# Block means by separate matmuls, later weight splits and a reordered second FFN in a fused attention and two-FFN kernel

## The edit

There are four parts. The block means of batch 0 are made as one tile of 32 rows by 512 columns on partitions 96 to 119, one chunk at a time among the early pairs, and the eight early pairs weigh them by two further matmuls each, into the same PSUM sums; the copies by DMA under the early window rows go. Loads of pair values move ahead of SyncE's wait for batch 1's maxima, and that wait and the loads of chunks 14 and 15 move one pair later. Weight splits in FFN 1 come one step later. In FFN 2 the order of VectorE at entry and end, the steps of the last weight splits, the order of the last second product, and the engine that copies the third bank of the result differ.

```diff
-    AHEAD = 2
+    AHEAD = 3
-    FILL = (0, 4, 3, 3)
+    FILL = (0, 5, 1)
+    MEANS = {2: (0,), 3: (1, 2), 4: (3, 4), 5: (5,)}
...
 # SyncE
-                if j == FIRST + 4:
+                load_v(j)
+                if j == FIRST + 5:
                     sp.wait_ge(ksum_done, B * NP)
                     sp.wait_ge(vsum_mm, B)
                     load_w(14)
                     load_w(15)
-                load_v(j)
...
 # GpSimd; ScalarE's win_hi_part likewise
-                if n + EARLY_CHUNKS < C:
-                    split_in(n + EARLY_CHUNKS)
-                    split_out(n + EARLY_CHUNKS)
+                if EARLY_CHUNKS <= n + AHEAD < C:
+                    split_in(n + AHEAD)
+                    split_out(n + AHEAD)
...
-                if n == STEPS + 2:
+                if n == STEPS + 5:
                     split_in(2 * C - 1)
-                if STEPS + 2 <= n < STEPS + 3 + LAG1:
-                    split_out(2 * C - 3 - LAG1 + n - STEPS)
+                if n - STEPS in (7, 9, 11):
+                    split_out(2 * C - 3 + (n - STEPS - 7) // 2)
...
 # TensorE: batch 0's means, 24 matmuls of 128 columns become 6 of 512
+                last = nc.tensor.matmul(vsum_bank(0), average[:, c, :],
+                                        v_rows[0][c // (VC // 2)][:, c % (VC // 2), :],
+                                        start=(c == 0), stop=(c == VC - 1))
...
 # weigh_values(j), j < FIRST
-                    pe.wait_ge(vsum_in[PAIR[j][1]], 16)
+                    pe.wait_ge(vsum_sb, 1)
...
+                    for h in range(2):
+                        nc.tensor.matmul(o_bank(j)[h * D:(h + 1) * D].rearrange("r u c -> r (u c)"),
+                                         vsum[0][WIN:KC, p * P + h * D:p * P + (h + 1) * D],
+                                         pt[WIN:KC, 2 * h * P:2 * (h + 1) * P], start=True, stop=False)
+                    for i in range(NB):
+                        u, e = i // 2, i % 2
+                        for h in range(2):
+                            cols = (2 * h + u) * P + e * QB
+                            last = nc.tensor.matmul(o_bank(j)[h * D:(h + 1) * D, u, e * QB:(e + 1) * QB],
+                                                    v_tile(j)[0:WIN, i, h * D:(h + 1) * D],
+                                                    pt[0:WIN, cols:cols + QB], start=False, stop=(i == NB - 1))
...
 # the last second product: low parts follow one bank behind, not two
-                    for d in range(4 + AHEAD):
+                    for d in range(4 + 1):
...
 # ScalarE
-            def spread_vsum():
-
-                act.wait_ge(vsum_sb, 1)
-                for p in range(NP):
-                    act.dma_start(v_early[WIN:KC, 2 * p:2 * p + 2].rearrange("r j i d -> r (j i) d"),
-                                  vsum_part(0, p, 2 * NB)).then_inc(vsum_in[p], 16)
...
-                for d in range(4):
+                for d in (0, 1, 3) if done == LAST else range(4):
...
-                if i == 4:
+                if i == 5:
                     copy_vsum(0)
-                    spread_vsum()
...
-                if m == 2:
+                if m == 5:
                     win_hi_part(2 * C - 1)
-                if 2 <= m < 3 + LAG1:
-                    wout_hi_part(2 * C - 3 - LAG1 + m)
+                if m in (7, 9, 11):
+                    wout_hi_part(2 * C - 3 + (m - 7) // 2)
...
 # VectorE
-                if n < 2:
-                    normalise(FIRST + n)
+                if n == 0:
+                    normalise(FIRST)
+                    normalise(FIRST + 1)
...
-            for n in range(STEPS, 2 * STEPS + 1):
-                m = n - STEPS
-                if m < STEPS:
... (square of step n)
-                if n == LAST - 1:
-                    clamp(LAST)
-                if m >= 1:
... (finish of step n - 1)
-                if m == LAG1 - 1:
-                    x2_lo_part(NT - 1, range(4))
-                if n < LAST - 1:
-                    clamp(n + 1)
+            square(STEPS)
+            clamp(STEPS + 1)
+            square(STEPS + 1)
+            finish(STEPS)
+            clamp(STEPS + 2)
+            x2_lo_part(NT - 1, range(4))
+            finish(STEPS + 1)
+            for n in range(STEPS + 2, 2 * STEPS):
+                square(n)
+                if n > STEPS + 2:
+                    finish(n - 1)
+                if n < LAST:
+                    clamp(n + 1)
+            finish(LAST)
...
+            dve.wait_ge(y_mm, 4 * LAST + 3)
+            nc.vector.tensor_scalar(result[NT - 1][2][:], y_bank[2], 1.0, None, ALU.mult).then_inc(third_copied, 1)
```

More of the change, by code:

```diff
@@ L128, in attention_ffn @@
         ksum = place("ksum", [P, B, NP, NS])[0]
-        vsum = [place(f"vsum{b}", [P, P])[0] for b in range(B)]
+        vsum = [place("vsum0", [P, DM])[0], place("vsum1", [P, P])[0]]
         q_ring = [place(f"q_ring{i}", [P, NB, QB])[0] for i in range(2)]
@@ L134, in attention_ffn @@
         negmax = place("negmax", [P, 3, NB])[0]
-        total = place("total", [P, 3, NB])[0]
+        total = place("total", [P, 3, NB, 2])[0]
         rtotal = place("rtotal", [P, 3, NB])[0]
@@ L207, in vsum_bank @@
         def vsum_bank(b):
-            return ps[:, 5 if b == 0 else 3, 0:P]
+            return ps[WIN:P, 5, 0:DM] if b == 0 else ps[:, 3, 0:P]
         def h_bank(n):
@@ L237, in attention_ffn @@
         warm_set = sem("warm_set")
+        total_set = sem("total_set")
         consts = sem("consts")
@@ L243, in attention_ffn @@
         keys_ready = sem("keys_ready")
-        vsum_in = [sem(f"vsum_in{p}") for p in range(NP)]
         scores_mm = sem("scores_mm")
@@ L278, in attention_ffn, with vsum_part @@
         y_copied = sem("y_copied")
+        third_copied = sem("third_copied")
         y_stored = [sem(f"y_stored{i}") for i in range(4)]
         block = ctx.enter_context(nc.Block())
-        def vsum_part(b, p, copies):
-            return vsum[b][p * BLOCK:p * BLOCK + NS, :].unsqueeze(1).broadcast_to([NS, copies, P])
+        def vsum_part(b, p):
+            return vsum[0][WIN:KC, p * P:(p + 1) * P] if b == 0 else vsum[1][p * BLOCK:p * BLOCK + NS, :]
         @block.sync
@@ L315, in load_v @@
                 sp.wait_ge(vsum_sb, b + 1)
-                sp.dma_start(v_ring[j % 2][WIN:KC, :, :], vsum_part(b, p, NB)).then_inc(vw_in[j % 2], 16)
+                sp.dma_start(v_ring[j % 2][WIN:KC, :, :], vsum_part(b, p).unsqueeze(1).broadcast_to([NS, NB, P])).then_inc(vw_in[j % 2], 16)
             def load_w_in(m):
@@ L401, in _ @@
                 for tb in range(4):
-                    sp.wait_ge(y_copied, 4 * t + tb + 1)
+                    if t == NT - 1 and tb == 2:
+                        sp.wait_ge(third_copied, 1)
+                    else:
+                        sp.wait_ge(y_copied, 4 * t + min(tb, 2) + 1 if t == NT - 1 else 4 * t + tb + 1)
                     r0 = t * T + tb * P
@@ L526, in _, with sum_values, sum_values_by_pair @@
                     split_out(C + n - MIX - LAG1 - 1)
-                if n == STEPS + 2:
+                if n == STEPS + 5:
                     split_in(2 * C - 1)
-                if STEPS + 2 <= n < STEPS + 3 + LAG1:
-                    split_out(2 * C - 3 - LAG1 + n - STEPS)
+                if n - STEPS in (7, 9, 11):
+                    split_out(2 * C - 3 + (n - STEPS - 7) // 2)
         @block.tensor
         def _(pe):
-            def sum_values(b):
-                pe.wait_ge(consts, 2)
+            def sum_values(c):
+                if c == 0:
+                    pe.wait_ge(consts, 2)
+                if c % (VC // 2) == 0:
+                    pe.wait_ge(vrow_in[c // (VC // 2)], 16)
+                last = nc.tensor.matmul(vsum_bank(0), average[:, c, :],
+                                        v_rows[0][c // (VC // 2)][:, c % (VC // 2), :],
+                                        start=(c == 0), stop=(c == VC - 1))
+                if c == VC - 1:
+                    last.then_inc(vsum_mm, 1)
+            def sum_values_by_pair():
                 for c in range(VC):
                     if c % (VC // 2) == 0:
-                        pe.wait_ge(vrow_in[c // (VC // 2)], 16 * (b + 1))
+                        pe.wait_ge(vrow_in[c // (VC // 2)], 32)
                     for p in range(NP):
-                        last = nc.tensor.matmul(vsum_bank(b)[p * BLOCK:(p + 1) * BLOCK, :], average[:, c, :],
-                                                v_rows[b][c // (VC // 2)][:, c % (VC // 2), p * P:(p + 1) * P],
+                        last = nc.tensor.matmul(vsum_bank(1)[p * BLOCK:(p + 1) * BLOCK, :], average[:, c, :],
+                                                v_rows[1][c // (VC // 2)][:, c % (VC // 2), p * P:(p + 1) * P],
                                                 start=(c == 0), stop=(c == VC - 1))
@@ L584, in weigh_values @@
                     pe.wait_ge(v_in[j], 16)
-                    pe.wait_ge(vsum_in[PAIR[j][1]], 16)
+                    pe.wait_ge(vsum_sb, 1)
```

(51 more changed lines are left out.)

## What the kernel has to compute

```python
B, H, S, D = 2, 8, 768, 64          # block 32, window 16
k_sum = k.reshape(B, H, 24, 32, D).max(axis=3)
v_sum = v.reshape(B, H, 24, 32, D).mean(axis=3)
scores_l = where(|pos_q - pos_k| < 16, q @ k.T / 8, -1e9)
scores_s = q @ k_sum.T / 8 + log(32)
a = softmax(concat([scores_l, scores_s], axis=-1))     # its sum gets 1e-9 added
x = (a @ concat([v, v_sum], axis=2)) -> 1536 tokens x 512
h = x @ w_in1;  x = (h * cos(h)) @ w_out1              # d_ff = 2048
h = x @ w_in2;  out = (h * tanh(softplus(h))) @ w_out2
```

## The kernel as it stood

| Quantity | Value |
|---|---|
| median of three runs | 633.48 us |
| the profiled execution, its own time | 635.26 us |
| its span | 633.4 us |
| PE busy | 600.8 us (95%) |
| DVE, ACT, POOL busy | 466.9, 319.8, 243.5 us |
| mean granted TensorE clock | 0.978 of full |
| DMA | 39.10 MB, 62 GB/s over the span |
| first-product matmul at L621, mean of one | 394 ns |

### One profiled run, no edit

How to read it: one execution, slowest core, us unless ns; L and a number is a source line. 1 busy time by engine, 2 the same in 40 slices (tenths; PEclk the granted TensorE clock), 3 DMA queues, 4 the chain that set the end, 5 groups by cost and what they waited for, 6 DMA issues and landing times.

```text
span 633.4 us, 8978 instructions
## 1 busy us (share of the span) xinstructions
PE 600.8 (95%) x3304; PEld 478.1 (75%) x3304; DVE 466.9 (74%) x838; ACT 319.8 (50%) x629; POOL 243.5 (38%) x230
## 2 busy tenths in 40 slices
PE   7487998999999999999999989999999999999995
PEld 6365776777777777888877767888888888888874
DVE  6358895876876665678888778888888777777763
ACT  5357555566665663334334654444544444544442
POOL 5466774742222122156676443222222222221221
PEclk9779997999999999999999999999999999999998
DMA  9997122211121100122223100000100000100001
GB/s 298 277 354 265 38 86 70 58 37 38 37 57 53 38 17 1 33 84 88 85 94 101 49 1 0 1 2 1 67 0 1 0 2 0 67 1 1 1 0 66
DMA packets 29850, 39.10 MB, mean 62 GB/s; under 512 B 10864, under 2 KB 16240, under 8 KB 29808
## 3 DMA queue, kind: packets, MB, share of 16 engines
q1 hardware_dynamic: 28992, 38.15, 19.5%
q10 hardware_dynamic: 816, 0.39, 0.3%
HBM read 34.21 MB, written 3.15 MB: 59 GB/s over the span
## 4 chain that ended last, share of the span: by engine, by line
PE 74%; DVE 14%; ACT 4%; issue 4%; DMA 2%; POOL 1%; SPq 1%; POOLq 0%; ACTq 0%; DVEq 0%
PE ps L663 33%; PE ps L620 12%; PE ps L622 11%; PE ps L621 11%; DVE arg L928 3%; DVE arg L930 3%; PE ps L597 2%; PE ps L560 2%; DMA v_early<-vsum 1%; DVE arg L924 1%; DVE turns L921 1%; PE ps L578 1%; ACT arg L826 1%; DVE g_raw L997 1%; DMA q_ring<-q_dram 1%
## 5 line engine op out<-in xcount | busy, mean ns | idle before, releaser
L620 PE MATMUL ps<-x_hi,win_hi 128*128 128x512 f32 x384 | 154.9, 404 | 0.0
L622 PE MATMUL ps<-x_hi,win_lo 128*128 128x512 f32 x384 | 151.6, 395 | 0.0
L621 PE MATMUL ps<-x_lo,win_hi 128*128 128x512 f32 x384 | 151.2, 394 | 0.0
L466 POOL TENSOR_TENSOR g_lo<-g_raw,g_hi 128x512 fp32r<-128x512 f32 x47 | 61.3, 1303 | 198.7 <-ACT g_hi L780 185.0
L462 POOL TENSOR_TENSOR g_lo<-arg,g_hi 128x512 fp32r<-128x512 f32 x48 | 69.9, 1456 | 101.8 <-ACT g_hi L777 101.8
L826 ACT ACTIVATE arg<-arg,bias_halfpi 128x512 f32<-128x512 f32 x48 | 34.7, 723 | 122.4 <-DVE arg L930 122.3
L620 PEld LDWEIGHTS ps<-x_hi,win_hi 128*128 128x128 f32 x384 | 72.7, 189 | 18.9 <-issue 2.1
L622 PEld LDWEIGHTS ps<-x_hi,win_lo 128*128 128x128 f32 x384 | 72.7, 189 | 16.4
L621 PEld LDWEIGHTS ps<-x_lo,win_hi 128*128 128x128 f32 x384 | 72.8, 190 | 15.2
L663 PE MATMUL ps<-wout_hi,g_hi 128*128 128x512 f32 x188 | 75.4, 401 | 6.9 <-POOL g_lo L466 6.9
L663 PE MATMUL ps<-g_hi,wout_hi 128*128 128x512 f32 x192 | 77.7, 404 | 0.6
(11 more groups left out here) (87 smaller groups left out, 978.7 us busy)
## 6 DMA issues: line engine op xcount, KB each, us to landing
win_raw<-w_in_dram SPq DMA_DIRECT2D x32, 256.0 KB, 3.4
wout_raw<-w_out_dram SPq DMA_DIRECT2D x32, 256.0 KB, 4.2
k_t<-k_dram SPq DMA_DIRECT2D x8, 400.0 KB, 9.1
v_rows<-v_dram SPq DMA_DIRECT2D x4, 768.0 KB, 11.0
keys_ring<-kw_dram SPq DMA_DIRECT2D x16, 192.0 KB, 3.0
v_ring<-vw_dram SPq DMA_DIRECT2D x16, 192.0 KB
out_dram<-result SPq DMA_DIRECT2D x12, 256.0 KB, 2.3
q_ring<-q_dram SPq DMA_DIRECT2D x16, 128.0 KB, 2.6
```

The lines of the kernel that those rows point to most:

```text
L466: nc.gpsimd.tensor_tensor(g2_lo[n % 3][:], g_raw[n % 2][:], g2_hi[n % 3][:].bitcast(F32), ALU.subtract).then_inc(g_lo_done, 1)
L620: nc.tensor.matmul(dst, win_hi[c][:, k, :], x_hi[t][k][:], start=(k == 0), stop=False)
L621: nc.tensor.matmul(dst, win_hi[c][:, k, :], x_lo[t][k][:], start=False, stop=False)
L622: last = nc.tensor.matmul(dst, win_lo[c][:, k, :], x_hi[t][k][:], start=False, stop=(k == KD - 1))
```

## A guess before measuring

TensorE, busy for 95% of the span, was taken as the bound, so only its idle time or half clock could be won. The terms 2.5 + 5.8 + 3.5 + 0.7 = 12.5 us gave 621.0 us, range 615 to 627.

## On the chip

The kernel now needs 0.87% less time.

The changed kernel took 629.03 us (628.65 to 629.58) beside 633.9 us (632.76 to 634.81) of the kernel before on the same chip: a ratio of 0.9913, with an interval of 0.9885 to 0.9941, thus 4.9 us less where 12.5 were forecast, and outside the range of 615 to 627. The profiled execution took 628.65 us, its span went from 633.4 to 626.9 us. The profiled execution of the kernel before (635.26 us) stood 1.4 us above its median, so the two traces lie 6.5 us apart where the medians lie 4.9.

What follows compares the result with a forecast made beforehand.

Steps and rivals of the forecast that it cites:

- the head: Up to the first steps of FFN 1: waits of 2 and 1.48 us go, less 1 us for the clock, giving 2.5 us.
- the order of loads: Later pair's queries at 97.98 us: the 3.30 us wait goes entirely, and 2.5 us of low clock behind it, together 5.8 us.
- FFN 2: Second FFN: 3.5 us back from the waits for g_lo and 0.7 us from moving one result copy to VectorE.
- The step that failed: Early pairs: the added matmuls were to fall into TensorE's longer wait at pair 10; no time was charged for them.
- that wait: TensorE's wait for pair 10's queries, at 53.69 us before, forecast to grow longer as it takes up most of the early gain.
- The clock: Head, behind the longer wait at pair 10: a lower TensorE clock was to cost 1 us of 3.5 us.
- The limit by DMA: Pair 10's queries stand behind some 15 MB of earlier loads on full DMA engines, landing an estimated 2 us earlier.
- the early 8.7 us: Wait of 8.68 us for copied block means: removed but not counted, as most becomes a longer wait at pair 10.
- the 3.5 us of g_lo's waits: FFN 2: of 6.9 us that TensorE waits for g_lo, 2.7 of them once at the end, 3.5 us were expected back.
- the 0.7 us of the copy: End of the kernel: one of four serial result copies, 2.26 us, moves to VectorE and gives 0.7 us.
- The way to a slower time that was forecast: Longer pair 10 wait leaves half clock, later splits delay first products, entry order gains nothing: 636 us; slower had chance 0.02.

## Review

### Why the prediction was half right, and wrong in its size

The sum was 12.5 us: 2.5 from the head (all that comes ahead of and among the first steps of FFN 1, with the eight early pairs in it), 5.8 from the order of loads, 3.5 + 0.7 from FFN 2. What came of each is read from the times at which the same second products begin in the traces before and after: the head lost 2.7 us by step 5 of FFN 1, the order of loads won 6.2 and lost 1.2 of them again behind, and FFN 2 won 4.1. So the head turned from a gain into a loss, and that makes 5.2 us of the 6.0 that the traces lack to the forecast.

**The step that failed** reads: "The added matmuls of the early pairs fall into that wait." They were put at nothing. With these matmuls alone left out the kernel took 623.4 us in place of 629.0 (by the ratios to the kernel before, 6.8 us less), and the second product of step 5 began 5.0 us sooner, which is 2.3 us sooner than in the kernel before: in sum, the rest of the head gives about the 2.5 us that were forecast. The wait for pair 10's queries, in whose shade the matmuls were to run, is 2.8 us long without them, and they themselves take 8.0 us. In the changed kernel there is no such wait, since TensorE itself became the limit: its two runs of matmuls per early pair, 1.12 us each, fill the stretch at a granted clock of 0.50 (the lower of the two levels, 1.2 GHz); pair 0 was weighed 4.9 us sooner than before, pair 7 4.2 us later. The main cause of the small gain is thus the added work on TensorE, 8.0 us of matmuls with the block means, put in the place of a DMA wait of 8.7 us: without these matmuls pair 7 was done 9.5 us sooner, and with the copies by DMA put back and all else as changed the kernel took 625.8 us, less than the 629.0 of the change. Of the 8.7 us, 3.8 were gone before the first weighing: TensorE is ready for it 2.1 us later than before (at 20.1 us in place of 17.9), as the means made as one tile of 512 columns take 5.9 us of TensorE where the small ones took 1.5, and it then waits 1.7 us for their copy by ScalarE.

The Trainium skill gives in "TensorE: Matmul & The Clock Gate", Back-to-back issue gap, the gap between single matmuls by a formula in the columns that stream, with no term for the rows. The trace agrees: the two matmuls with 24 rows and 256 columns take 1.12 us per pair, as long as the eight with 96 rows and 64 columns. Splitting 120 rows into 96 and 24 doubled the work, and this could have been priced beforehand from the row of the old weighing, 1.12 us at the low clock, times eight pairs.

**The clock** was foreseen behind the wait, with 1 us, and not through the whole head. It fell to half at 22.9 us, just behind an idle gap of 1.7 us, and stayed there until 46.8 us although TensorE was busy for nearly all of that time; before, it was at half from 22.4 us, within the wait of 8.7 us, to 39.2. With matmuls of nothing put among the early pairs it stayed at full for most of the stretch, the added matmuls took 5.2 us in place of 8.0, and the kernel was faster (626.3 us) in spite of 10.2 us of useless work. The low clock made the added work dear by 2.8 us; the 5.2 us that it takes at the full clock are the larger part. What made the clock fall stays open, since matmuls of nothing went into the gap and behind it in one run.

**The limit by DMA** at pair 10 exists: with the copies put back TensorE waits 4.4 us there, with the added matmuls left out 2.8, behind DMA engines with a share of 1.07. But the prediction let these queries land by the 15 MB of loads ahead of them alone, 2 us sooner; with the added matmuls left out the scores that need them begin 3.1 us sooner (50.6 us in place of 53.7). SyncE issues them only when pair 7 has been weighed: at 46.9 us before, at 41.9 with the added matmuls left out, at 51.1 in the changed kernel, where SyncE waits 12.5 us for this weighing and the DMA engines stand nearly idle from 45 to 49 us. There TensorE comes so late that the loads are in time. That the early 8.7 us would not be won in full was right for a reason that never came to bear.

**The order of loads** was put at 5.8 us. Between the same two second products the kernel won 6.2; with the old order put back alone SyncE waited 24.7 us for batch 1's maxima, TensorE 4.2 us for the queries behind them, the clock was at half after it, and the kernel took 632.8 us, 4.0 more by the ratios to the kernel before and 5.0 by the span. The mechanism was right; the size is nearer to 5.0, since 1.2 us were lost again in the steps 6 to 12 behind the wait (40.4 us in place of 39.2), which was not foreseen. This loss goes with the order of loads: with the old order put back alone these steps take 39.2 us, with any other of the edits tried 40.0 to 40.4. The steps 0 to 5 show the like: they take 32.6 us in the three kernels in which TensorE waited for pair 10's queries, and 34.1 in the four in which it did not. So of a wait that is taken away some 1.2 to 1.5 us came back in the steps behind it. In the traces TensorE's waits for ScalarE's copy of the transposed probabilities grew there, three of 0.9 us in all in the steps 6 to 12 where there was none; why the steps slow down is not shown beyond that.

**FFN 2** was put at 4.2 us and gave 4.1, but its terms did not come as put, and the sum is right in part by luck. For the 3.5 us of g_lo's waits there are some 2.2: 3.1 at the entry and 1.3 at the end, where the wait of 2.7 us for the last g_lo but one is 1.6 us now, less 2.2 in between, mostly where the last weight splits of GpSimd now delay the low part of g three times by 0.47 us of TensorE's waiting and a little behind each. For the 0.7 us of the copy there are 0.4 between the last matmul and the end. The missing 1.6 us were made up by a clock that the sum did not have: behind the last wait the granted clock had been 0.57 (from 624 to 627 us) and is 1.00 now, and the matmuls there take 5.9 us in place of 7.4. With the old order of FFN 2 put back alone its stretch took 4.0 us longer by the trace, and the kernel 3.0 us by the ratios. By the traces the order of loads is the largest single gain of the change, 5.0 us against 4.1; the ratios, 4.0 and 3.0, do not tell the two apart.

The way to a slower time that was forecast, a long stretch at half clock behind a longer wait at pair 10, came true in the half clock alone: it stood ahead of pair 7's weighing and behind no such wait, and no first product waits for the later splits in the trace.

### What to carry to other kernels

Work that is added "in the shade of a wait" has to be priced as if it were on the path, at the lower clock, before it is written off: the row of the nearest like instruction gives the price, and the wait's own length is all the shade there is. When a wait is taken away, ask which engine is the next to be full in that stretch, and compare the two. Ask too whether the load waited for is issued by time or by the work ahead of it. A load that stands behind another engine's wait in an in-order queue is worth looking for: moving two lines of issue order gave 4 to 5 us here, where the whole new head lost time.

### What the runs showed of the hardware that was not expected

TensorE's granted clock stayed at 0.50 from 22.9 to 46.8 us in the changed kernel although the profile shows the engine busy for 14.06 of 15.50 us and then for 3.00 of 3.00; it rose behind the first six matmuls of FFN 1's first product. A busy share alone does not tell at which clock the work runs, and the granted clock has to be read beside it. Nor does the program tell when the clock moves: behind the same idle gap of 1.67 us it fell at 22.0 to 24.3 us in four of the kernels here, and with the copies by DMA put back it was at half from 20.4 to 30.7 us where the kernel before, which weighs these pairs by the same matmuls, had it at half from 22.4 to 39.2. The same matmuls of an early pair took 1.12 us at 0.50 and 0.69 at 1.00. The Trainium skill ("TensorE: Matmul & The Clock Gate", What's actually happening) knows the same two levels, 1.2 and 2.4 GHz. That work of no use, 10.2 us of it, can pay for itself by the clock, is shown by the run with fillers here: 0.9856 of the time before in place of 0.9913, with intervals that do not overlap.
